# A chunked delta-rule scan ahead of two feed-forward layers: one PSUM bank for y, two for the key products, and VectorE inverts round 2 instead of round 3

**Trace summary.** The page is one execution under the profiler, slowest core; times in us unless marked ns, Lnnn a source line. Parts: engine busy times, 40 slices in busy tenths (PEclk is TensorE's granted clock), DMA queues, the critical chain, the costliest instruction groups (busy, mean ns, idle before and its releaser), DMA issues.

```text
span 1099.3 us, 25704 instructions
## 1 busy us (share of the span) xinstructions
PE 1026.6 (93%) x10186; PEld 866.3 (79%) x10186; DVE 667.3 (61%) x1124; ACT 588.9 (54%) x1160; POOL 463.3 (42%) x737
## 2 busy tenths in 40 slices
PE   8667776798999999999999999999999999999998
PEld 6466666788878888888888888888888888888887
DVE  5975587243569888788878889753343433334332
ACT  3644444333479787787778778553333333333332
POOL 4284804683068877877887788300000000000000
PEclk9898999898999999999999999999999999999999
DMA  9968787576512010100101012040101001010000
GB/s 215 207 126 196 167 186 158 123 165 172 129 58 76 12 58 1 58 1 6 54 1 58 1 58 71 30 130 0 58 1 43 16 1 58 1 58 1 5 25 29
DMA packets 177816, 77.27 MB, mean 70 GB/s; under 512 B 139456, under 2 KB 165184, under 8 KB 176576
## 3 DMA queue, kind: packets, MB, share of 16 engines
q1 hardware_dynamic: 167712, 70.90, 26.0%
q10 hardware_dynamic: 9984, 4.72, 1.7%
HBM read 54.63 MB, written 20.71 MB: 69 GB/s over the span
## 4 chain that ended last, share of the span: by engine, by line
PE 80%; POOL 7%; issue 4%; DVE 4%; DMA 2%; ACT 1%; SPq 1%; ACTq 1%; POOLq 0%; DVEq 0%
PE ps L1178 12%; PE ps L1179 12%; PE ps L1180 12%; PE ps L1164 12%; PE ps L1165 12%; PE ps L1166 12%; POOL shared L452 3%; POOL scan_x L445 3%; PE ps L553 2%; PE ps L539 1%; PE ps L567 1%; PE ps L588 1%; DVE scan_x L894 1%; DVE shared L901 1%; PE ps L514 1%
## 5 line engine op out<-in xcount | busy, mean ns | idle before, releaser
L1164 PE MATMUL ps<-x_split,weights 128*128 128x512 f32 x576 | 225.1, 391 | 2.3 <-DVE g_lo L1325 1.8
L1165 PE MATMUL ps<-x_split,weights 128*128 128x512 f32 x576 | 224.6, 390 | 0.0
L1166 PE MATMUL ps<-x_split,weights 128*128 128x512 f32 x576 | 224.6, 390 | 0.0
L1178 PE MATMUL ps<-g_hi,weights 128*128 128x512 f32 x576 | 224.4, 390 | 0.1
L1179 PE MATMUL ps<-g_lo,weights 128*128 128x512 f32 x576 | 224.3, 389 | 0.0
L1180 PE MATMUL ps<-g_hi,weights 128*128 128x512 f32 x576 | 224.2, 389 | 0.0
L1335 DVE TENSOR_TENSOR common<-common 128x512 f32<-128x512 f32 x96 | 66.3, 691 | 135.4 <-ACT common L1237 133.8
L1243 ACT ACTIVATE g_hi<-common 128x512 fp32r<-128x512 f32 x96 | 60.7, 633 | 140.7 <-PE ps L1180 134.6
L1164 PEld LDWEIGHTS ps<-x_split,weights 128*128 128x128 f32 x576 | 108.2, 188 | 25.6 <-DVE g_lo L1325 2.3
L1399 POOL TENSOR_TENSOR common<-common 128x512 f32<-128x512 f32 x96 | 124.5, 1297 | 8.1 <-POOL common L1392 0.2
L1406 POOL TENSOR_TENSOR common<-common,g_hi 128x512 f32<-128x512 f32 x96 | 124.3, 1295 | 7.7 <-DVE g_hi L1313 7.7
(11 more groups left out here) (117 smaller groups left out, 1861.7 us busy)
## 6 DMA issues: line engine op xcount, KB each, us to landing
scan_late<-kq_in SPq DMA_DIRECT2D x10, 896.0 KB, 7.1
shared<-w_in SPq DMA_DIRECT2D x32, 192.0 KB, 2.6
shared<-w_out SPq DMA_DIRECT2D x32, 192.0 KB, 2.7
scan_late<-q_in SPq DMA_DIRECT2D x12, 448.0 KB, 4.6
x_first<-y_t ACTq DMA_DIRECT2D x48, 96.0 KB, 3.2
shared<-x_first SPq DMA_DIRECT2D x6, 768.0 KB, 5.9
x_second<-shared SPq DMA_DIRECT2D x6, 768.0 KB, 4.2
shared<-x_second SPq DMA_DIRECT2D x6, 768.0 KB, 5.9
```

The source lines that it names most:

```text
L1164: pe.matmul(bank(n), lo, x_hi[:, slot, k, :], start=(k == 0), stop=False)
L1165: pe.matmul(bank(n), hi, x_lo[:, slot, k, :], start=False, stop=False)
L1166: mm = pe.matmul(bank(n), hi, x_hi[:, slot, k, :], start=False, stop=(k == KT - 1))
L1178: pe.matmul(ps_y[m], lo, g_hi[:, d, :], start=(f == 0), stop=False)
```

**Old kernel.**

- median of three runs: 1102.5 us
- profiled execution, its own time: 1101.08 us
- span of that profile: 1099.3 us
- mean granted TensorE clock: 0.981
- TensorE busy: 1026.6 us (93%)
- VectorE busy: 667.3 us (61%)
- ScalarE busy: 588.9 us (54%)
- GpSimd busy: 463.3 us (42%)

**Task.**

```python
def _attn_ref(q, k, v, beta):
    k_n = k / (np.linalg.norm(k, axis=-1, keepdims=True) + 1e-06)
    for t in range(S):
        kt, vt, bt = (k_n[:, :, t], v[:, :, t], beta[:, :, t, None])
        y[:, :, t] = np.einsum('bhd,bhde->bhe', q[:, :, t], state)
        v_old = np.einsum('bhde,bhd->bhe', state, kt)
        state = state + bt[:, :, :, None] * np.einsum('bhd,bhe->bhde', kt, vt - v_old)
...
    h = x @ w_in; P = a[0] + a[1]*h + a[2]*h**2 + a[3]*h**3
    Q = 1.0 + np.abs(b[0]) * np.abs(h) + np.abs(b[1]) * h**2
    x = (P / (Q + 1e-06)) @ w_out
...
    x = np.maximum(x @ w_in2, 0.0) ** 2 @ w_out2
```

**Change tried.** VectorE now inverts round 2, in slices of 7 operations in steps 7 to 15, and GpSimd inverts rounds 1, 3, 4 and 5. INV_OUT says in which step the queue of SyncE stores a round's inverse. The y of all groups uses one PSUM bank, so m_and_q waits until the y before has been read; the key products alternate between two banks and wait for the reads of the group two before. ScalarE takes y and the state ahead of the cross product.

```diff
-    INV_OUT = (None, 6, 13, 23, 28, 36)
-    DVE_ROUND, DVE_STEPS, DVE_OPS = 3, range(13, 23), 6
+    INV_OUT = (None, 6, 15, 22, 30, 37)
+    DVE_ROUND, DVE_STEPS, DVE_OPS = 2, range(7, 16), 7
...
-        ps_y = [in_bank(4, P, C), in_bank(6, P, C)]
+        ps_y = in_bank(4, P, C)
-        NP_BANK = 7
+        NP_BANKS = (6, 7)
...
-            return in_bank(g % 8 if g < UPFRONT else NP_BANK, P, 2 * C)
+            return in_bank(g % 8 if g < UPFRONT else NP_BANKS[g % 2], P, 2 * C)
...
-                elif g == UPFRONT:
+                elif UPFRONT <= g < UPFRONT + 2:
                     pe.wait_ge(p_copied, UPFRONT)
-                elif g > UPFRONT:
-                    if g - 1 in DVE_N:
-                        pe.wait_ge(n_first, dve_n(g - 1))
+                elif g >= UPFRONT + 2:
+                    if g - 2 in DVE_N:
+                        pe.wait_ge(n_first, dve_n(g - 2))
                     else:
-                        pe.wait_ge(n_ready, act_n(g - 1))
-                    pe.wait_ge(p_ready, g - UPFRONT)
+                        pe.wait_ge(n_ready, act_n(g - 2))
+                    pe.wait_ge(p_ready, g - 1 - UPFRONT)
...
-                if n >= 2:
-                    pe.wait_ge(y_ready, n - 1)
+                if n > 0:
+                    pe.wait_ge(y_ready, n)
...
+                if n >= 2:
+                    take_y(n - 2)
+                    take_state(n - 2)
                 if n < GROUPS:
                     take_cross(n)
-                if n >= 2:
-                    take_state(n - 2)
-                    take_y(n - 2)
```

More of the change, by code:

```diff
@@ L593, in m_and_q @@
                         own = rows_of(e)
-                        pe.matmul(ps_y[n % 2][rows_of(1 - e), p, :], z_all[own, n % 2, p, 0:H2],
+                        pe.matmul(ps_y[rows_of(1 - e), p, :], z_all[own, n % 2, p, 0:H2],
                                   group(n)[own, p, D2:D2 + C], start=(p == 0), stop=(n % CHUNKS == 0),
@@ L612, in y_and_state @@
                             feats = rows_of(e, D)
-                            mm = pe.matmul(ps_y[n % 2][rows_of(1 - e), p, :], state[feats, (n + 1) % 2, p, :],
+                            mm = pe.matmul(ps_y[rows_of(1 - e), p, :], state[feats, (n + 1) % 2, p, :],
                                            mq[feats, n % 2, p, D:D + C], start=False, stop=True, skip_group_check=True)
@@ L625, in stay_warm @@
                 for _ in range(3):
-                    pe.matmul(banks[NP_BANK][:, 0:P], ident, ident, start=True, stop=True)
+                    pe.matmul(banks[NP_BANKS[1]][:, 0:P], ident, ident, start=True, stop=True)
             pe.wait_ge(const_ready, ZERO_CONST)
@@ L739, in take_y @@
                     act.wait_ge(y_stored[d % 2], 32 * (d // 2))
-                act.activation(y_t[:, d % 2, :, n % 2, :], ps_y[n % 2][0:ROWS], ACT.Copy).then_inc(y_ready, 1)
+                act.activation(y_t[:, d % 2, :, n % 2, :], ps_y[0:ROWS], ACT.Copy).then_inc(y_ready, 1)
             def store_y(d):
```

**Outcome.** Change in run time: +0.69%.

The changed kernel is slower. Its median is 1107.88 us (1105.37 to 1113.02, 5 runs) against 1101.44 us of the kernel before in the same runs; the ratio is 1.0069, with a 95% interval of 1.0044 to 1.0093. That is 5 to 10 us. The profiled execution after took 1110.38 us, with a span of 1108.6 us (before 1101.08 and 1099.3), so it shows some 9 us of difference.

The account below looks back on a forecast made before the run. The prediction took TensorE in the scan to be bound by hand-overs. Waits 5.5 us plus VectorE's stop 2 us, less 3.5 us for bank and order, gave 4 us slower, rounded down to 1105.5 us, range 1098.5 to 1111.

Parts of the forecast that it names:

- The new wait at step 16: Scan, step 16: TensorE stands about 10 us for round 2's inverse, from 0.56, 2.1 and 7.5 us.
- The wait at step 24: Scan, step 24: round 3's store goes out some 4.3 us sooner; 1 to 2 us of the 6.0 stay.
- Moving VectorE's operations from steps 13 to 22 into steps 7 to 15: Scan: VectorE's 60 operations stop stretching steps 16 to 22 and stretch 8 to 15 instead, about even.
- second product bank: Scan, key products: it can't give its 8.4 us of waits for VectorE; counted as 2.5 us gained.
- ScalarE's new order: Scan, ScalarE taking y and the state ahead of the cross product: counted as 1 us gained.
- the first inverse holds step 8: Up to step 8 the first GpSimd inverse holds the scan, so the second bank counts 2.5 us, not 8.4.
- VectorE's stop for the blocks of round 2: Around step 7: blocks requested only at 94.41, about when wanted, so VectorE stands still once, 2 us.
- the sum, 4 us rounded down to 3: Whole kernel: 5.5 + 2 - 3.5 = 4 us slower, rounded down a little, since TensorE's gaps may hide VectorE's work.
- The case for a faster kernel: Steps 8 to 12 hide most operations, 16 to 22 shorten, two banks give 5 us: 1097 us; faster 0.27.

**Why the prediction was right, and where its sum was right by chance.**

The forecast was 3 us slower than the 1102.5 us of before, as the likeliest case, with 1105.5 us; measured were 1107.88 us, a ratio of 1.0069. The direction and the main cause were right; several terms of the sum were mis-sized, and their errors partly cancelled.

A round is the set of inverses for eight steps of the scan: round 2 is first read for step 16, round 3 for step 24, round 5 for step 40. Each inverse is stored to DRAM by SyncE's queue and loaded back.

The main cause of the loss: VectorE's inversion was moved to a round that it finishes in the step just ahead of its use, and the stores of GpSimd's inverses were given later places in SyncE's queue. TensorE waits 23.1 us for inverses in place of 7.8 us. Ending VectorE's slices two steps earlier (with 9 operations each in place of 7) took the 10.4 us wait away and brought the kernel back to 1.0008 of before; storing the inverses of rounds 3 to 5 earlier took the waits of 5.3 and 4.1 us away and brought it back to 1.0007; both together gave 0.9965.

- The new wait at step 16, forecast as about 10 us, measured 10.4 us. It was built from VectorE's other work in step 15 (0.56 us), the four last operations of the inversion (2.1 us) and 7.5 us from the last operation to the arrival; in the profile after, the last operation ended at 144.99 and TensorE started at 152.57, 7.6 us. Here the mechanism and the size were right.
- The wait at step 24 was to shrink from 6.0 to 1 or 2 us, because GpSimd would have round 3 early and the store could follow right behind a load of the queue. GpSimd was early, at 167.91 us, but 5.3 us stayed. This step failed because a queue's place was taken for a time: the store stands behind the stores of a later group's blocks, and those wait for ScalarE in step 22, which moved with the steps. The store started at 192.21, 24 us after the inverse was done. Against the start of the same work in step 23 it went out 3.1 us sooner than before, where 4.3 was counted, and from its start to TensorE it took 9.9 us and not 7.6: it took 4.75 us to land where 3.58 was seen before. Why the way was longer is open.
- The wait at step 40, 4.1 us, was not forecast at all. The store of round 5 had gone from step 36 to 37 and so behind a load of step 37 that waited 6.6 us for VectorE (L339 for L908): the inverse was done at 262.9 us, its store started at 266.17 and took 6.56 us to land. Before, the store went out as soon as the inverse was done (259.24), and TensorE didn't wait. I had read the new places only for rounds 2 and 3.
- The wait at step 8, 1.7 us before, was not counted either and rose to 3.3 us.
- Moving VectorE's operations from steps 13 to 22 into steps 7 to 15 was called about even. With the second product bank the profiles fit that: the steps from 8 to 15 took 38.2 us, against 38.9 before. But before, these steps hold a gap of 4.3 us that no wait explains, and after, a like gap of 4.1 us falls into step 19. Without the two gaps steps 8 to 15 are 3.5 us longer and steps 16 to 23 are 5.6 us shorter. Without the second bank the move is not even: the move alone measured 1.0136, and the waits for VectorE to empty the only product bank rose from 14.2 to 26.8 us.
- The second product bank was put at 2.5 us. With VectorE's old slices the banks (with ScalarE's new order) measured 0.9988, about 1 us; beside the moved slices they are worth the difference of 1.0136 and 1.0069, about 7 us with an uncertainty of some 5. It was one term where there are two, by what VectorE does in the same steps. That the first inverse holds step 8, the reason given for the small term, fits the traces: 10.4 of the 14.2 us of waiting for the one bank lay ahead of step 8, and step 8 started at 104.37 us with one bank and at 104.05 with two. In kernels that leave out part of that inverse's arithmetic, so that it comes early, step 8 came at 105.17 us with one bank and at 100.53 with two. But this was no faster time in the medians (1100.11 and 1099.12 us), so the hold isn't shown to be the whole reason.
- VectorE's stop for the blocks of round 2, forecast as 2 us, was 4.76 us of idle time on VectorE. It shows no cost with the new banks: step 8 started at 103.84 with the stop and at 104.05 with the banks alone. With the move alone, on the old banks, step 8 came at 107.44, 3.1 us late, so the stop may be paid where TensorE waits for that bank; these are single profiles, in which equal code moved step 8 by 1.8 us.
- ScalarE's new order was put at 1 us. Alone it measured 1.0015 with an interval of 0.9989 to 1.0042, which settles no sign.

So the sum, 4 us rounded down to 3, came near the measured 6 to 8 us partly by luck: a wait that stayed and one that was missed, about 8 us together, were partly covered by a bank gain that was larger than counted. In halves, the move was counted at 7.5 us and measured 15 (1.0136), and the banks with the new order were counted at 3.5 us and won back about 7.

The case for a faster kernel was that gaps in TensorE hide VectorE's operations and later steps get shorter. Its second half is right in kind: with the slices gone, steps 16 to 23 took 37.8 us instead of 39.3, and without the gap of 4.1 us in step 19 they would have been 0.8 us shorter each. It was too small against the waits.

**What to carry to other kernels.**

A piece of background work that is cut into slices is paid by the distance between its last slice and its use, with the whole way through memory in between, here 7.6 us or about one and a half steps; keep that distance free first, and only then level the engines' load. A store in an in-order queue is late when it stands behind another that waits, and when it comes ahead of its data it blocks what stands behind it: compare the time at which the data was done with the time at which the store started, for each round. And a freed buffer's worth is not its row of waits before: measure it together with the change that loads the engine which empties it.

The best kernel here took the banks, left VectorE on its old round, and ended that round two steps earlier (0.9945 of before).

**What the runs showed of the hardware.**

SyncE's queue is held up by a wait at its head. In a kernel with VectorE's round 3 in slices of 10 operations and the last three stores placed at steps 19, 27 and 35, the store of the last inverse came ahead of its data, and nothing started in the queue for 17.6 us (248.57 to 266.20), of which 17.1 us were the wait for GpSimd's last operation. The DMA engines were busy 28% of that stretch, and the loads behind the store started at once after it (266.58). The Trainium skill says in "DMA: Bandwidth & Descriptors", section "Anatomy of one DMA — SWDGE (gpsimd) path", that semaphore waits happen on the issuing sequencer before dispatch. The trace agrees, and for SyncE's queue, which that section isn't about.

The same store of an inverse (512 KB) took from 2.7 to 6.4 us from issue to landing in the kernel before and from 2.9 to 6.8 us in the kernel after, five stores in each, and four stores of blocks in a row took from 1.91 to 8.67 us in the queue. The spread was not traced to a cause. The Trainium skill puts the fixed part of a DMA at about 2.0 us in "DMA: Bandwidth & Descriptors", section "Anatomy of one DMA — SWDGE (gpsimd) path", and the movement of the bytes comes on top. Every one of these stores took longer than 2.0 us, and the store, the load behind it and what lies between them took about 7.6 us at step 16 and 9.9 us at step 24 of the kernel after. So a kernel that sends data through memory should take this time from its own trace.

TensorE's clock fell around the long wait: in 145 to 160 us of the kernel after, with the wait of 10.4 us until 152.57, the mean granted clock was 0.58, on average near the lower of its two levels (1.2 GHz); before, it was 1.00 (2.4 GHz) in the same stretch. TensorE had stood still from 142.1 to 152.57. The granted clock was 0.67 in 142.5 to 147 us and 0.50, the lower level, from 147 to 157 us, so the first 4.4 us of matmuls behind the wait ran at it too; in 157 to 160 us it was 0.88. The view by windows of the kernel after has, for 110 to 145 us and for 145 to 160 us, the length, busy us and count of TensorE, its weight loads, VectorE, ScalarE and GpSimd, then the clock, the DMA share and GB/s:

```profile
110.00:145.00 35.00, 24.32 (x746) 21.84 (x740) 32.84 (x88) 14.33 (x46) 12.81 (x56) 0.94 0.92 183
145.00:160.00 15.00, 7.43 (x196) 7.43 (x198) 3.39 (x5) 3.65 (x11) 13.43 (x21) 0.58 0.34 81
```

TensorE has gaps that no semaphore of the trace explains. Before, one of 4.3 us fell at L567 into step 11; after, one of 4.09 us fell at L618 into step 19. I see nothing in the change that asks for that shift, and what such a gap waits for the trace doesn't show. Gaps of this size are as large as most terms of this study, so single profiles can't settle them and the ratios of many runs have to.
